# Loading attention's exponent rows in two pairs of batches per chunk instead of all four at once

## The chip, the cores and the metric

The kernel runs on one core of a Trainium2 chip. The metric is the time of one launch in device microseconds (us). A profiled execution gives a span, from the first instruction to the last, and beside it the execution's own time, which is a little longer.

## The reference

Three layers follow one another. The first is an attention with gates (4 batches, 8 heads, 768 tokens, heads of 40); it is written as a recurrence over the tokens:

```python
for t in range(S):
    m_new = np.maximum(f_gate[:, :, t] + m, i_gate[:, :, t])
    f_stab = np.exp(f_gate[:, :, t] + m - m_new)
    i_stab = np.exp(i_gate[:, :, t] - m_new)
    ...
    C = f_stab * C + i_stab * (vt kt^T);  n = f_stab * n + i_stab * kt
    ...
    y[:, :, t] = o * h_tilde / denom
```

(the lines on C and n are shortened here: C is a 40 x 40 state for each batch and head, n its normalizer, o the sigmoid of an output gate). The second layer gives each of the 3072 tokens to one of 8 experts with room for 384 each, by sorted logits of 320 x 8 weights, and runs the expert's two matmuls with a ReLU between them. The third is a matmul pair whose product is multiplied out: (x w_a) * (x w_b), then w_out.

## The kernel before, in words

**Attention by chunks.** The tokens are cut into 6 chunks of 128 (C), and within a chunk the 4 batches are taken in turn. One batch of one chunk, with its 8 heads, is a *unit*; unit u is batch b = u mod 4 of chunk c = u div 4, 24 in all. Within a chunk the recurrence is turned into matmuls: psS holds the scores of keys and queries, psE the exponents, one 128 x 128 square a head, psI what the state gives, psC what is added to the state, psO the output of the chunk's own tokens, psT transposes and logits.

**The exponent rows.** The exponent of token s's share in token t is a sum of a row that depends on s and one that depends on t. Each row is written as three bfloat16 parts, so that a matmul (`exponents`, L398 to L406) of `arow` by `mrow` makes psE. The parts are computed once on VectorE for all tokens, stored to `parts_dram` (L206, L208) and loaded back in the layout of the matmul, chunk by chunk, by `load_rows` (L184 to L189): two loads into arow (for two halves of the heads) and two into mrow, each 3 partitions of 16 (batch, head) rows of 128 tokens. There is one buffer each of arow and mrow, so the loads of chunk c may only begin when the matmuls of chunk c - 1 have read them.

**The order on TensorE** (`chunk`, L436 to L477). For each unit u: psI, psC, the logits of unit u - 2, psO, then the scores of unit u + 1, the exponents of unit u + 2 and the transposes of unit u - 1. So the exponents of chunk c's first unit stand in the last half of chunk c - 1: in unit 4c - 2. TensorE waits there for all four loads of the chunk:

```python
pe.wait_ge(sm["row_in"], 64 * (c + 1))
```

**The order on SyncE** (`chunk`, L193 to L222). SyncE issues attention's input loads in program order, and waits between them. For each unit of a later chunk: wait for the scores of the same batch one chunk ago (s_ready), load `qks` (keys and queries, two loads of 160 KB); wait for psO of that earlier unit (o_ready), load `toks` (keys, values and zeros by tokens, 324 KB). Behind the second batch of the chunk stand the row loads:

```python
if b == 1:
    sp.wait_ge(sm["e_ready"], c * B)
    load_rows(c)
```

that is, when the exponents of all units of the chunk before are through. At the end of a chunk come the output gates of the next (`load_gates`, 640 KB). In the first chunk nothing is waited for but the parts' store and zeroed buffers, and the row loads stand between toks of unit 0 and qks of unit 1.

**The other engines.** ScalarE takes the exponentials of psE (`decay`, L366), issues the loads of `qst`, copies the transposed outputs to `xt` (L358) and once a chunk, behind the decay of its last unit, does a block of its own: a table load, the sigmoid of the next chunk's gates (L332), and an exponential that brings the first table back (L373). GpSimd weighs the values (`wv`, L267), masks decay (L273) and adds up the state. VectorE multiplies scores and decay (`prob`, L591) and does the rest. Chunks 1 to 4 are one loop in the program (`each`), chunks 0 and 5 are written out.

**Behind attention** VectorE searches for the experts' tokens, and SyncE loads an expert's weights when the search has named it (L832 waits for expert_at); then TensorE does the experts and the third layer with few gaps.

Of the kernel before, what the change touches and what calls it, by code (L numbers as in the profile page):

```python
# [16 lines left out]
P = 128  # L17
B, H, S, D = 4, 8, 768, 40
# [14 lines left out]
HALF = 64  # L33
HH = H // 2
# [6 lines left out]
def at_least(eng, sem, value):  # L41

    if not isinstance(value, int) or value > 0:
        eng.wait_ge(sem, value)


def each(eng, n, turn):

    turn(0)
    with eng.Fori(1, n - 1) as i:  # L50
        turn(i)
    turn(n - 1)


def build(nc, qk, tok, ig, fg, w_gate, w1, w2, w_a, w_b, w_out, out, xs, parts):
    with ExitStack() as ctx:
        logit = ctx.enter_context(nc.sbuf_tensor("logit", [P, TILES, E], F32))
        identf = ctx.enter_context(nc.sbuf_tensor("identf", [P, P], F32))

        wa = ctx.enter_context(nc.sbuf_tensor("wa", [P, 5, F2], F32R))  # L60
        wb = ctx.enter_context(nc.sbuf_tensor("wb", [P, 5, F2], F32R))
        second = (wa, wb)
        wab_in = [ctx.enter_context(nc.semaphore(name)) for name in ("wa_in", "wb_in")]
        fixed = search_tensors(nc, ctx)
        with ExitStack() as inner:
            wab_raw = attention(nc, inner, logit, identf, qk, tok, ig, fg, w_gate, w_a, w_b, wab_in, xs, parts, fixed)
        with ExitStack() as inner:
            experts(nc, inner, logit, identf, second, wab_raw, wab_in, w_out, w1, w2, xs, out, fixed)
# [17 lines left out]
def attention(nc, ctx, logit, identf, qk, tok, ig, fg, w_gate, w_a, w_b, wab_in, xs, parts, fixed):  # L86
# [6 lines left out]
    def sem(name):  # L93
        return ctx.enter_context(nc.semaphore(name))
# [66 lines left out]
    a3_ready wrow_sub wrow_exp drow_sub drow_exp ddiag_done gw_mm gw_ready dec_mm dec_ready ident_zero  # L161
    e_ready exp_done i_ready cs_ready t_ready xt_copied s_ready p_done o_ready l_ready l_copied state_added
    state_done i_used o_used den_half den_done r_done scale_done y_ready og_in gate_ready wv_ready wg_zero y_zero
    y_out1 y_out0 row_in parts_out diag_done st_scaled masked mrow_zero made cast_done reloaded""".split()
    sm = {n: sem(n) for n in names}
    qk_in = [sem(f"qk_in{b}") for b in range(B)]
    tok_in = [sem(f"tok_in{b}") for b in range(B)]
    qst_in = [sem(f"qst_in{b}") for b in range(B)]

    block = ctx.enter_context(nc.Block())  # L170

# [3 lines left out]
    @block.sync  # L175
    def _(sp):
        sp.dma_start(gf, fg).then_inc(sm["gates_in"], 16)
        sp.dma_start(gi, ig).then_inc(sm["gates_in"], 16)

        def load_gates(c):  # L180
            sp.dma_start(gate[:, bass.ds(c, 1), :, :].rearrange("p c b n -> p (c b) n"),
                         tok[bass.ds(c, 1), :, :, TOK:TOK + DM].rearrange("c b t n -> t (c b) n")).then_inc(sm["og_in"], 16)

        def load_rows(c):  # L184
            for i, slot, at in ((0, arow, 0), (1, mrow, 3)):
                src = parts[i].rearrange("(h z) k s -> z k h s", z=2)
                for z in range(2):
                    sp.dma_start(slot[z * HALF + at:z * HALF + at + 3, :, :, :].rearrange("k b h t -> k (b h) t"), src[z, :, :, bass.ds(c * P, P)]
                                 ).then_inc(sm["row_in"], 16)  # L189

        load_gates(0)

        def chunk(c):  # L193
            for b in range(B):
                u = c * B + b

                if not isinstance(c, int) or c:
                    sp.wait_ge(sm["s_ready"], u - B + 1)
                for z in range(2):
                    sp.dma_start(qks[b][z * HALF:z * HALF + D, :, :, :],  # L200
                                 qk[bass.ds(c, 1), b, :, :, z * HH:(z + 1) * HH, :].rearrange("c d a h t -> (c d) a h t")
                                 ).then_inc(qk_in[b], 16)
                if isinstance(c, int) and c == 0:
                    if b == 0:
                        sp.wait_ge(sm["a3_ready"], 3)
                        sp.dma_start(parts[0], a3[:, :, :]).then_inc(sm["parts_out"], 16)  # L206
                        sp.wait_ge(sm["m3_ready"], 3)
                        sp.dma_start(parts[1], m3[:, :, :]).then_inc(sm["parts_out"], 16)  # L208
                        sp.dma_start(toks[b][:, 0:TOK], tok[c, b, :, 0:TOK]).then_inc(tok_in[b], 16)
                        sp.wait_ge(sm["parts_out"], 32)  # L210
                        sp.wait_ge(sm["zeroed"], 3 * B)
                        load_rows(0)
                    else:
                        sp.dma_start(toks[b][:, 0:TOK], tok[c, b, :, 0:TOK]).then_inc(tok_in[b], 16)
                else:
                    sp.wait_ge(sm["o_ready"], u - B + 1)
                    sp.dma_start(toks[b][:, 0:TOK], tok[bass.ds(c, 1), b, :, 0:TOK].rearrange("c t n -> (c t) n")).then_inc(tok_in[b], 16)
                    if b == 1:
                        sp.wait_ge(sm["e_ready"], c * B)
                        load_rows(c)  # L220
            if not (isinstance(c, int) and c == C - 1):
                load_gates(c + 1)  # L222
        each(sp, C, chunk)

        sp.wait_ge(sm["y_ready"], (C - 2) * B)
        for i, w in enumerate((w_a, w_b)):
            sp.dma_start(wab_raw[:, i, 0:2, :], w[0:2 * P, :].rearrange("(k p) f -> p k f", p=P)).then_inc(wab_in[i], 16)
            sp.dma_start(wab_raw[0:64, i, 2, :], w[2 * P:DM, :]).then_inc(wab_in[i], 16)
            sp.dma_start(wab_raw[64:P, i, 2, :], w[2 * P:DM, :]).then_inc(wab_in[i], 16)
# [153 lines left out]
    def _(pe):  # L383
# [13 lines left out]

        def exponents(u, c, b):  # L398

            pe.wait_ge(sm["row_in"], 64 * (c + 1))  # L400
            at_least(pe, sm["exp_done"], u)
            for h in range(HH):
                for z in range(2):
                    rows = slice(z * HALF, z * HALF + D)
                    last = pe.matmul(psE[:, z * HH + h, :], arow[rows, b, h, :], mrow[rows, b, h, :], start=True, stop=True)
            last.then_inc(sm["e_ready"], 1)  # L406
# [18 lines left out]
        def logits(v, n):  # L425
# [3 lines left out]
            last.then_inc(sm["l_ready"], 1)  # L429

        exponents(0, 0, 0)
        scores(0, 0, 0)
        exponents(1, 0, 1)

        def chunk(c):
            for b in range(B):  # L436
# [39 lines left out]
                if not last_two:  # L476
                    exponents(u + 2, *after)  # L477
# [1123 lines left out]
```

## Time and profile before

| what | value |
|---|---|
| median of 3 runs | 877.52 us (877.22 to 879.18) |
| the profiled execution, its own time | 874.91 us |
| its span | 873.2 us |
| TensorE (PE) busy | 784.0 us, 90% |
| VectorE (DVE) busy | 600.9 us, 69% |
| ScalarE (ACT) busy | 287.4 us, 33% |
| GpSimd (POOL) busy | 147.9 us, 17% |
| moved by DMA | 66.63 MB |

The profile shows one execution. A row of a timeline gives the start, the duration, the engine, the line of the program and the operation, its output and inputs (numbers of buffers left out), and in square brackets how long the engine stood idle before it and what ended that. PE is TensorE's matmuls, PEld its weight loads; SPq is SyncE's queue, whose rows are the issue of a load and not its transfer. A mean over the span says little on a stage; what a change is worth is read from the stage in which it lies.

### The profile page before, as it was taken

Reading aid. Unit: us, or ns where it says so; the run is one execution under the profiler, and the core shown is the slowest. Engines: PE = TensorE matmul, PEld = TensorE weight load, DVE = VectorE, ACT = ScalarE, POOL = GpSimd, SP = SyncE. Lnnn points to the kernel's source line nnn. Section 1 sums busy time; section 2 is a strip of 40 time slices with the busy share of each in tenths; the row PEclk is TensorE's granted clock in tenths of the full one; section 3 lists DMA queues with packets and bytes.
Section 4 is the critical chain, followed back from the end, with each engine's and each line's share of the span. In section 5 each row is a group of like instructions: output and inputs, shape, how many; then the busy total and the mean of one; then the engine's idle time right before and its main releaser. Section 6 shows DMA issues by size and latency. Waiting matters only on the chain.

```text
span 873.2 us, 16474 instructions
## 1 busy us (share of the span) xinstructions
PE 784.0 (90%) x5794; PEld 728.6 (83%) x5794; DVE 600.9 (69%) x1776; ACT 287.4 (33%) x522; POOL 147.9 (17%) x186
## 2 busy tenths in 40 slices
PE   0999999533899999999999999999999999999995
PEld 0899999422788988988898888988888999999994
DVE  7688898888777866876677677767766783464321
ACT  4334443402333422342234225223422342342221
POOL 6656666101000110110011001100110101011001
PEclk9999999755999999999999999999999999999998
DMA  3867778106002300320040013002200220220000
GB/s 110 238 208 209 211 213 284 52 0 199 25 23 68 90 24 1 105 60 15 0 148 30 0 43 112 23 0 66 89 23 0 81 74 25 65 89 24 1 2 23
DMA packets 51624, 66.63 MB, mean 76 GB/s; under 512 B 6376, under 2 KB 42232, under 8 KB 51576
## 3 DMA queue, kind: packets, MB, share of 16 engines
q1 hardware_dynamic: 37352, 50.31, 19.2%
q10 hardware_dynamic: 11856, 7.87, 3.1%
q0 software_dynamic: 2368, 7.88, 2.7%
q8 instruction: 22, 0.36, 0.2%
q14 instruction: 26, 0.21, 0.1%
HBM read 57.88 MB, written 8.16 MB: 76 GB/s over the span
## 4 chain that ended last, share of the span: by engine, by line
PE 49%; DVE 17%; DMA 5%; ACT 4%; issue 3%; SPq 2%; POOL 1%; DVEq 0%; ACTq 0%
PE acc L893 17%; PE psB L893 16%; PE psA L893 14%; DMA w_raw<-in_w_dram 4%; DVE ab L1430 3%; ACT a_sb L1166 2%; DVE cmp L1190 1%; DVE ab_lo L1435 1%; ACT w_hi L1096 1%; DVE w_lo L1352 1%; DVE at_slot L1328 1%; PE psT L985 1%; DVE w_lo L1348 1%; PE psT L1004 1%; SPq L841 1%
## 5 line engine op out<-in xcount | busy, mean ns | idle before, releaser
L893 PE MATMUL psA<-x_hi,wa 128*128 128x384 f32 x480 | 135.7, 345 | 0.0
L893 PE MATMUL psB<-x_hi,wb 128*128 128x384 f32 x480 | 134.6, 342 | 0.0
L1430 DVE TENSOR_TENSOR ab<-a_sb,psB 128x384 f32<-128x384 f32 x96 | 53.1, 553 | 84.0 <-ACT a_sb L1166 82.9
L1166 ACT COPY a_sb<-psA 128x384 f32<-128x384 f32 x96 | 45.9, 478 | 170.2 <-PE psB L893 170.2
L893 PE MATMUL psA<-x_lo,wa 128*128 128x384 f32 x288 | 99.2, 344 | 0.0
L861 POOL DMA_INDIRECT xg<-xs_dram,idx_g x24 | 24.8, 1032 | 437.9 <-DVE idx_g L1342 433.0
L893 PE MATMUL psB<-x_lo,wb 128*128 128x384 f32 x288 | 97.6, 339 | 0.0
L893 PE MATMUL acc<-wo_hi,ab_hi 128*128 128x320 f32 x288 | 91.5, 318 | 5.0 <-DVE ab_lo L1435 4.9
L893 PE MATMUL acc<-wo_lo,ab_hi 128*128 128x320 f32 x288 | 90.4, 314 | 0.0
L893 PE MATMUL acc<-wo_hi,ab_lo 128*128 128x320 f32 x288 | 89.4, 310 | 0.0
L893 PEld LDWEIGHTS psB<-x_hi,wb 128*128 128x128 f32 x480 | 86.8, 188 | 1.0
L893 PEld LDWEIGHTS psA<-x_hi,wa 128*128 128x128 f32 x480 | 84.1, 188 | 0.0
L1159 ACT CAST ab_hi<-ab 128x384 fp32r<-128x384 f32 x96 | 49.3, 514 | 82.8 <-DVE ab L1430 82.8
L1435 DVE TENSOR_TENSOR ab_lo<-ab,ab_hi 128x384 fp32r<-128x384 f32 x96 | 53.1, 553 | 14.1 <-ACT ab_hi L1159 13.9
L873 POOL DMA_INDIRECT out_dram<-o_sb,idx_s x24 | 25.1, 1044 | 218.6 <-ACT o_sb L1115 213.8
L893 PEld LDWEIGHTS acc<-wo_hi,ab_hi 128*128 128x128 f32 x288 | 54.2, 188 | 8.6 <-DVE ab_lo L1435 7.5
L893 PEld LDWEIGHTS psA<-x_lo,wa 128*128 128x128 f32 x288 | 54.2, 188 | 0.5
L893 PEld LDWEIGHTS psB<-x_lo,wb 128*128 128x128 f32 x288 | 54.1, 188 | 0.4
L893 PEld LDWEIGHTS acc<-wo_lo,ab_hi 128*128 128x128 f32 x288 | 54.3, 188 | 0.0
L893 PEld LDWEIGHTS acc<-wo_hi,ab_lo 128*128 128x128 f32 x288 | 54.2, 188 | 0.0
L471 PE MATMUL psO<-toks,prob 128*128 128x96 f32 x384 | 47.8, 279 | 0.0
L471 PEld LDWEIGHTS psO<-toks,prob 128*128 128x128 f32 x384 | 46.0, 196 | 0.0
(260 smaller groups left out, 1733.7 us busy)
## 6 DMA issues: line engine op xcount, KB each, us to landing
w_raw<-in_w_dram SPq DMA_DIRECT2D x32, 320.0 KB, 3.6
w_raw<-in_w_dram SPq DMA_DIRECT2D x32, 256.0 KB, 3.2
toks<-in_tok_dram SPq DMA_DIRECT2D x24, 324.0 KB, 3.6
qks<-in_qk_dram SPq DMA_DIRECT2D x48, 160.0 KB
w_raw<-in_w_dram SPq DMA_DIRECT2D x64, 64.0 KB, 3.2
gate<-in_tok_dram SPq DMA_DIRECT2D x6, 640.0 KB, 5.5
xs_dram<-y ACTq DMA_DIRECT2D x24, 160.0 KB, 3.6
qst<-in_qk_dram ACTq DMA_DIRECT2D x48, 60.0 KB
```

The costliest lines, as they stand in the source:

```text
L471: last = pe.matmul(psO[:, h * DA:h * DA + NP_], prob[n][:, h, :], toks[b][:, H * D + h * DA:H * D + h * DA + NP_], start=True, stop=True)
L841: sp.dma_start(w1_raw[n][64:P, 2, :], w1e[2 * P:DM, cols_]).then_inc(raw_in[n], 16)
L861: pool.indirect_dma_start(out=xg[:, t, 0:DM], out_offset=None, in_=xrows, in_offset=bass.IndirectOffsetOnAxis(ap=idx_g[:, t:t + 1], axis=0 ...
L873: pool.indirect_dma_start(out=out, out_offset=bass.IndirectOffsetOnAxis(ap=idx_s[:, t:t + 1], axis=0), in_=o_sb[:, t, :], in_offset=None). ...
L893: last = pe.matmul(ps, w, x, start=start, stop=stop)
L985: last = pe.matmul(psG, cmp[:, js, :].rearrange("p j i -> p (j i)"), ohc[:, js, :].rearrange("p j e -> p (j e)"), start=(n == 0), stop=(n ...
L1004: pe.matmul(psF, ones[:, :], full[:, :], start=True, stop=True).then_inc(sm["spread"], 1)
L1096: act.copy(w2_hi[q][:, :, 0:DM], w2_raw[n][:, :, :]).then_inc(sm["w_hi_done"], 1)
L1159: act.copy(ab_hi[g % 2][:, :], ab[g % 2][:, :]).then_inc(sm["ab_hi_ready"], 1)
L1166: act.copy(a_sb[g % 2][:, :], psA[g % 2][:, 0:CAP]).then_inc(sm["a_copied"], 1)
L1430: dve.tensor_tensor(ab[g % 2][:, :], a_sb[g % 2][:, :], psB[g % 2][:, 0:CAP], ALU.mult).then_inc(sm["ab_done"], 1)
L1435: dve.tensor_tensor(ab_lo[g % 2][:, :], ab[g % 2][:, :], f32(ab_hi[g % 2][:, :]), ALU.subtract).then_inc(sm["ab_ready"], 1)
```

## The change

`load_rows` takes a range of batches, and loads only that part of arow and mrow; it is called twice a chunk, for batches 0 and 1 and for batches 2 and 3. Each pair has its own semaphore (`row_in[0]`, `row_in[1]`), and the exponents of a batch wait for its pair's. In a later chunk the loads of a pair stand behind qks of the pair's first unit and wait for the exponents of the same two batches one chunk before; in the first chunk both pairs stand where the one call stood.

```diff
--- before.py
+++ after.py
@@ -161,11 +161,12 @@
     a3_ready wrow_sub wrow_exp drow_sub drow_exp ddiag_done gw_mm gw_ready dec_mm dec_ready ident_zero
     e_ready exp_done i_ready cs_ready t_ready xt_copied s_ready p_done o_ready l_ready l_copied state_added
     state_done i_used o_used den_half den_done r_done scale_done y_ready og_in gate_ready wv_ready wg_zero y_zero
-    y_out1 y_out0 row_in parts_out diag_done st_scaled masked mrow_zero made cast_done reloaded""".split()
+    y_out1 y_out0 parts_out diag_done st_scaled masked mrow_zero made cast_done reloaded""".split()
     sm = {n: sem(n) for n in names}
     qk_in = [sem(f"qk_in{b}") for b in range(B)]
     tok_in = [sem(f"tok_in{b}") for b in range(B)]
     qst_in = [sem(f"qst_in{b}") for b in range(B)]
+    row_in = [sem(f"row_in{n}") for n in range(B // 2)]
 
     block = ctx.enter_context(nc.Block())
 
@@ -181,12 +182,12 @@
             sp.dma_start(gate[:, bass.ds(c, 1), :, :].rearrange("p c b n -> p (c b) n"),
                          tok[bass.ds(c, 1), :, :, TOK:TOK + DM].rearrange("c b t n -> t (c b) n")).then_inc(sm["og_in"], 16)
 
-        def load_rows(c):
+        def load_rows(c, b0, b1):
             for i, slot, at in ((0, arow, 0), (1, mrow, 3)):
                 src = parts[i].rearrange("(h z) k s -> z k h s", z=2)
                 for z in range(2):
-                    sp.dma_start(slot[z * HALF + at:z * HALF + at + 3, :, :, :].rearrange("k b h t -> k (b h) t"), src[z, :, :, bass.ds(c * P, P)]
-                                 ).then_inc(sm["row_in"], 16)
+                    sp.dma_start(slot[z * HALF + at:z * HALF + at + 3, b0:b1, :, :].rearrange("k b h t -> k (b h) t"),
+                                 src[z, :, b0 * HH:b1 * HH, bass.ds(c * P, P)]).then_inc(row_in[b0 // 2], 16)
 
         load_gates(0)
 
@@ -209,15 +210,16 @@
                         sp.dma_start(toks[b][:, 0:TOK], tok[c, b, :, 0:TOK]).then_inc(tok_in[b], 16)
                         sp.wait_ge(sm["parts_out"], 32)
                         sp.wait_ge(sm["zeroed"], 3 * B)
-                        load_rows(0)
+                        load_rows(0, 0, 2)
+                        load_rows(0, 2, B)
                     else:
                         sp.dma_start(toks[b][:, 0:TOK], tok[c, b, :, 0:TOK]).then_inc(tok_in[b], 16)
                 else:
+                    if b % 2 == 0:
+                        sp.wait_ge(sm["e_ready"], u - B + 2)
+                        load_rows(c, b, b + 2)
                     sp.wait_ge(sm["o_ready"], u - B + 1)
                     sp.dma_start(toks[b][:, 0:TOK], tok[bass.ds(c, 1), b, :, 0:TOK].rearrange("c t n -> (c t) n")).then_inc(tok_in[b], 16)
-                    if b == 1:
-                        sp.wait_ge(sm["e_ready"], c * B)
-                        load_rows(c)
             if not (isinstance(c, int) and c == C - 1):
                 load_gates(c + 1)
         each(sp, C, chunk)
@@ -397,7 +399,7 @@
 
         def exponents(u, c, b):
 
-            pe.wait_ge(sm["row_in"], 64 * (c + 1))
+            pe.wait_ge(row_in[b // 2], 64 * (c + 1))
             at_least(pe, sm["exp_done"], u)
             for h in range(HH):
                 for z in range(2):
```

On SyncE, the last chunk (written out; the turns of the loop have the same order), before. s_ready, o_ready and e_ready count scores, psO and exponents that are done; the number behind qks and toks is the batch:

```order
L200 DMA qks0<-in_qk_dram 40x2x512 [waits s_ready]
L217 DMA toks0<-in_tok_dram 128x648 [waits o_ready]
L200 DMA qks1<-in_qk_dram 40x2x512 [waits s_ready]
L217 DMA toks1<-in_tok_dram 128x648 [waits o_ready]
L188 DMA arow<-parts_dram 3x16x128 [waits e_ready]
L188 DMA mrow<-parts_dram 3x16x128 x2
L200 DMA qks2<-in_qk_dram 40x2x512 [waits s_ready]
```

The same place now:

```order
L201 DMA qks0<-in_qk_dram 40x2x512 [waits s_ready]
L189 DMA arow<-parts_dram 3x8x128 [waits e_ready]
L189 DMA mrow<-parts_dram 3x8x128 x2
L222 DMA toks0<-in_tok_dram 128x648 [waits o_ready]
L201 DMA qks1<-in_qk_dram 40x2x512 [waits s_ready]
L222 DMA toks1<-in_tok_dram 128x648 [waits o_ready]
L201 DMA qks2<-in_qk_dram 40x2x512 [waits s_ready]
L189 DMA arow<-parts_dram 3x8x128 [waits e_ready]
L222 DMA toks2<-in_tok_dram 128x648 [waits o_ready]
```

The loads of a chunk's first pair have moved ahead of toks of batch 0, past two toks and one qks; those of the second pair stand behind qks of batch 2 instead of ahead of it. (Each qks is two loads, and each arow two, of which one row is shown.)

On SyncE, the first chunk, before:

```order
L209 DMA toks0<-in_tok_dram 128x648
L188 DMA arow<-parts_dram 3x16x128 [waits zeroed,parts_out]
L188 DMA arow<-parts_dram 3x16x128
L188 DMA mrow<-parts_dram 3x16x128 x2
L200 DMA qks1<-in_qk_dram 40x2x512 x2
```

and now:

```order
L189 DMA arow<-parts_dram 3x8x128 [waits zeroed,parts_out]
L189 DMA arow<-parts_dram 3x8x128
L189 DMA mrow<-parts_dram 3x8x128 x2
L189 DMA arow<-parts_dram 3x8x128 x2
L201 DMA qks1<-in_qk_dram 40x2x512 x2
```

Eight row loads of half the size stand ahead of qks of unit 1 where there were four. On TensorE nothing moves; the wait ahead of the exponents names another semaphore.

## Rows read from the trace of the kernel before

**Rows 1.** The page: TensorE's busy tenths in 40 slices of 21.8 us.
```profile
PE   0999999533899999999999999999999999999995
```

**Rows 2.** Waits of TensorE, 0 to 260 us: total us, times, longest.
```profile
PE psE L405 <- DMA mrow<-parts_dram: 0.9, 1, 0.9
```

**Rows 3.** Timeline of TensorE, 35 to 52 us, units 2 to 4.
```profile
37.46 0.83 PE L454 MATMUL psI<-state,qst 120*128 120x123 f32 x6
...
41.29 1.16 PE L414 MATMUL psS<-qks 40*128 40x128 f32 x16
43.40 0.40 PE L405 MATMUL psE<-mrow,arow 40*128 40x128 bf16 x8 [0.95 <-DMA mrow<-parts_dram]
...
44.11 0.83 PE L454 MATMUL psI<-state,qst 120*128 120x123 f32 x6
...
45.41 0.81 PE L428 MATMUL psT<-wg,xt 128*128 128x96 f32 x6
...
49.64 0.83 PE L454 MATMUL psI<-state,qst 120*128 120x123 f32 x6
```

**Rows 4.** Timeline of TensorE, the next boundary of chunks.
```profile
64.53 1.16 PE L414 MATMUL psS<-qks 40*128 40x128 f32 x16
65.52 0.39 PE L405 MATMUL psE<-mrow,arow 40*128 40x128 bf16 x8
```

**Rows 5.** Timeline of SyncE, issues in chunk 0 and for chunk 1.
```profile
18.54 0.61 SPq L188 DMA_DIRECT2D arow<-parts_dram  x2
19.20 0.64 SPq L188 DMA_DIRECT2D mrow<-parts_dram  x2
...
26.39 0.46 SPq L181 DMA_DIRECT2D gate<-in_tok_dram  x1
27.23 1.79 SPq L200 DMA_DIRECT2D qks<-in_qk_dram  x2
...
38.22 0.68 SPq L188 DMA_DIRECT2D mrow<-parts_dram  x2
```

**Rows 6.** DMA issues from 18 to 46 us: KB each, median us to landing.
```profile
toks<-in_tok_dram SPq DMA_DIRECT2D x6, 324.0 KB, 6.6
gate<-in_tok_dram SPq DMA_DIRECT2D x1, 640.0 KB, 9.6
```

**Rows 7.** Timeline of SyncE, issues for chunk 2.
```profile
50.41 1.85 SPq L200 DMA_DIRECT2D qks<-in_qk_dram  x2
...
53.70 0.36 SPq L217 DMA_DIRECT2D toks<-in_tok_dram  x1
...
60.56 0.71 SPq L188 DMA_DIRECT2D arow<-parts_dram  x2
```

**Rows 8.** Timelines of TensorE, GpSimd and VectorE, units 0 and 1.
```profile
22.82 0.61 PE L405 MATMUL psE<-mrow,arow 40*128 40x128 bf16 x8 [0.50 <-issue]
25.01 0.66 PE L405 MATMUL psE<-mrow,arow 40*128 40x128 bf16 x8
27.01 1.09 POOL L273 TENSOR_SCALAR_AFFINE_SELECT decay<-decay 128x1024 f32<-128x1024 f32 x1
32.46 1.23 DVE L591 TENSOR_TENSOR prob<-psS,decay 128x1024 f32<-128x1024 f32 x1
```

**Rows 9.** Timeline of ScalarE, its block for chunk 1's gates.
```profile
38.03 1.03 ACT L366 ACTIVATE decay<-psE 128x1024 f32<-128x1024 f32 x1
...
43.37 0.20 ACT L373 ACTIVATE reload<-reload 128x1 f32<-128x1 f32 x1
44.31 0.48 ACT L358 COPY xt<-psT 128x384 f32<-128x384 f32 x1 [0.73 <-PE psT L422]
```

**Rows 10.** Waits of SyncE, 0 to 280 us.
```profile
SPq L832 <- DVE expert_at L1274: 45.7, 2, 32.8
...
SPq L217 <- PE psO L471: 38.5, 20, 3.6
```

**Rows 11.** Busy time by engine: stretch, TensorE, weight loads, VectorE, ScalarE, GpSimd, TensorE's granted clock.
```profile
225.00:230.00 5.00, 5.00 (x24) 4.44 (x23) 3.92 (x11) 0.49 (x1) 0.00 (x0) 0.66 0.00 0
```

## The prediction

> **What bounds the kernel now.** I read the page first. Its slices show TensorE at 9 tenths nearly throughout, in attention (the first seven slices) as well as in the experts behind it [rows 1]. A change in attention's loads can therefore count only where TensorE itself stands still for them, or for an engine that they hold up.
>
> So I read TensorE's waits next, over the first 260 us. One row there names a DMA of attention: the exponents' matmuls (psE) waited for mrow once, 0.9 us [rows 2]. Attention has 24 units of work, four in each of six chunks; five chunks come after the first, and only one of them waited.
>
> Then the timeline, to find which. Scores of unit 3 start at 41.29 us, and the exponents of unit 4, chunk 1's first, at 43.40, after 0.95 us of idle matmul time [rows 3]. At the next boundary, where nothing is waited for, the same two starts lie 65.52 - 64.53 = 0.99 us apart [rows 4]. So here the exponents came 43.40 - 41.29 - 0.99 = 1.12 us late. The length of the units says the same: from one psI to the next it takes 44.11 - 37.46 = 6.65 us around the wait and 49.64 - 44.11 = 5.53 us after it, 1.12 us less [rows 3].
>
> Why only there? The last of chunk 1's four row loads was issued by 38.90 us (38.22 + 0.68) [rows 5], and the exponents began 4.5 us later. The DMA engines were crowded then: toks issued between 18 and 46 us took 6.6 us to land in the median, 640 KB of gates 9.6 us [rows 6]. One chunk on, loads issued from 60.56 us on [rows 7] had landed when the exponents came at 65.52.
>
> **The change, part by part.**
>
> *The first pair's loads move up.* For chunk 1 they now stand right behind qks of unit 4, issued from 27.23 us for 1.79 [rows 5]. The wait put ahead of them asks for the exponents of units 0 and 1, done by 25.7 (25.01 + 0.66) [rows 8]: nothing stands in the queue behind it for long. With the later start worked out below, 1.3 us, the four are issued from about 30.3 to 31.8. The trace has no landing for rows alone. From one side the 4.5 us above: they are there at 36.3. From the other the slowest load of this stretch, 9.6 us [rows 6]: 41.4. Both lie before 42.28 (41.29 + 0.99), when TensorE would now want them. I take the first, which is a row load's own, and the wait as gone: **-1.12 us**, with 0.95 (the idle matmul time alone) as the smaller end.
>
> *What is late next there?* TensorE would run 1.12 us earlier from 42.28 on, and the logits of unit 1 would come at 45.41 - 1.12 = 44.29 [rows 3]. They need xt from ScalarE, which is busy with the gates of chunk 1 until 43.57 (43.37 + 0.20) and then copies for 0.48, to 44.05 [rows 9]: 0.24 to spare. So ScalarE's block is the next limit, and it would give no more than 1.12 + 0.24 = 1.36 if TensorE came still earlier.
>
> *Eight row loads at the start instead of four.* Four were issued from 18.54 to 19.84 us [rows 5], so four more push all that follows on SyncE back by 1.3 us: qks and toks of units 1 to 3, the gates of chunk 1, qks of unit 4. Toks of unit 1 go to GpSimd, whose mask for unit 1 ends at 28.10 (27.01 + 1.09); even with the whole 1.3 on it, it ends at 29.4, and VectorE takes it at 32.46 [rows 8]. The gates of chunk 1 land at 26.39 + 9.6 = 36.0, then 37.3; ScalarE gets to them when decay is done, at 39.06 (38.03 + 1.03) [rows 5, 6, 9]. Cost 0; without these covers, of 3.1 and 1.8 us, it would be up to the 1.3. The first exponents want the first four loads only, which keep their place.
>
> *Four more loads in each of five chunks.* Two issues in the loop take 0.68 us [rows 5], so this is 1.4 us more of SyncE per chunk. SyncE waits 38.5 us in all for o_ready [rows 10]. Behind the first pair stand toks of the chunk's first unit: at chunk 2, qks end at 52.26 (50.41 + 1.85), the four loads would end at 53.7, and toks go out at 53.70 now [rows 7]. A slip of 0.2 us at most; these toks are used two units later, 11 us, and land in 6.6 [rows 6]. The second pair only changes places with qks of the chunk's third unit, and toks stand behind both before and after. Cost 0.
>
> *The bytes* stay: twice 3 x 8 x 128 for 3 x 16 x 128. *TensorE* waits as often as before, on another semaphore: 0.
>
> *Passing it on.* Behind attention nothing goes by a fixed time: SyncE waits 45.7 us for the search's choice (expert_at) before it asks for an expert's weights [rows 10]. So 1.12 us earlier at the end of attention is 1.12 us earlier at the end.
>
> **Sum.** -1.12 us: the profiled execution (874.91 us, 873.2 of it span) would be 873.8. It lies 2.6 us under the median of the runs shown, 877.52; from that median I forecast **876.4 us**, 0.13% less. About 0.2%, 1.75 us, is what a measurement of this kernel can tell from no change. By this reckoning the gain is real and too small to be seen.
>
> **A rule against the change.** The first four row loads, issued from 18.54 us on, had all landed when the exponents began at 22.82 [rows 5, 8]: 4.3 us for the four of them. The Trainium skill ("DMA: Bandwidth & Descriptors", sections "Anatomy of one DMA" and "Measured") gives a transfer a fixed cost of about 2.0 us whatever its size and advises against small ones; if that held the queue, four would take 8 us, and the four added at the start would put everything behind them back by as much. By the same section most of it is the wait for the receipt of the write, which can overlap, and the trace agrees with that part, with its 4.3 us.
>
> **The rivals.**
>
> 1. *The clock's dip behind the search falls otherwise.* From 225 to 230 us TensorE is busy throughout, with a mean granted clock of 0.66 [rows 11]: 5 x 0.34 = 1.7 us are lost there against full speed. For it: the profiled execution lies 2.6 us under the median, so executions differ by pieces of this size. Against: no instruction of the change is near, and a shift by 1.1 us can take the dip away or add to it. Without the dip: 876.4 - 1.7 = 874.7. With one more: 878.1. The Trainium skill ("TensorE: Matmul & The Clock Gate", Part 1) says that the moment of the rise differs between runs of one kernel; one trace can't show that.
>
> 2. *The wait stays*, or ScalarE's block takes its place. For that the loads would have to land 11.6 us after the last issue, against 9.6 for the slowest seen. Time: 877.5, no change.
>
> 3. *Slower: chunk 1's gates come too late.* They now stand behind eight row loads. From 39.06 us on, each us that they are late pushes ScalarE's block, xt, the logits of unit 1 and TensorE back [rows 9]. It begins to count at a slip of 3.1 us; I expect 1.3. At 3.1 + 0.24 + 1.12 + 1.75 = 6.2 us it has eaten the gain and lost 0.2%: 879.3 and more. The gates would have to take 14.5 us to land.
>
> **How the numbers follow.** Forecast 0.62 (of it 0.08 that the measured medians, which come from runs between 877.22 and 879.18, fall more than 0.2% apart), clock better 0.17, clock worse 0.06, wait stays 0.10, slower 0.05. Faster by over 0.2%: 0.17 + 0.08 = 0.25. Slower: 0.05 and 0.01 of the clock, 0.06. The rest, 0.69, is within. The range goes from 874.5, the clock's better case, to 878.2, its worse one, and takes in 0.95 as well as 1.12; outside lie the late gates and the tails, under 0.2 in all.
>
> **What would show it.** Right: no wait of psE for mrow, the unit around 37 to 43 us at 5.5 us from psI to psI, chunk 1's row loads on SyncE at 30 to 32 us, the search beginning 1.1 us earlier. Wrong: a wait of TensorE on xt, of ScalarE on the gates, or of GpSimd on toks in the first two chunks; or an end that moves by 2 us or more while attention's end moves by 1.1, which would put the rest behind the search.

## The result, and the profile after

The changed kernel takes 872.32 us in the median of 9 runs (869.96 to 875.09), the kernel before 877.51 in as many (873.30 to 879.18): a ratio of 0.9948, 95% interval 0.9927 to 0.9968. In a second comparison the ratio was 0.9957 (0.9939 to 0.9974). So the change saves about 0.5%, 4 to 5 us, where 0.13% was forecast: right in direction, wrong by a factor of four in size, and outside the range.

The profiled execution of the changed kernel takes 872.32 us, 870.6 of it span; 2.6 us less than the one shown before. The timeline of TensorE around the first boundary, the counterpart of [rows 3]:

```profile
36.48 0.83 PE L456 MATMUL psI<-state,qst 120*128 120x123 f32 x6
...
40.30 1.16 PE L416 MATMUL psS<-qks 40*128 40x128 f32 x16
41.71 0.40 PE L407 MATMUL psE<-mrow,arow 40*128 40x128 bf16 x8 [0.24 <-DMA mrow<-parts_dram]
...
42.42 0.83 PE L456 MATMUL psI<-state,qst 120*128 120x123 f32 x6
...
47.95 0.83 PE L456 MATMUL psI<-state,qst 120*128 120x123 f32 x6
```

The wait is shorter but not gone: 0.24 us of idle matmul time for 0.95, and the exponents are 41.71 - 40.30 - 0.99 = 0.42 us late for 1.12. The unit takes 42.42 - 36.48 = 5.94 us for 6.65. That is 0.7 us. All of it began 1 us earlier besides, at psI 36.48 for 37.46; this comes from psO of unit 0, in the same timeline of the changed kernel and of the kernel before:

```profile
28.27 2.00 PE L473 MATMUL psO<-toks,prob 128*128 128x96 f32 x16
```

```profile
28.26 2.99 PE L471 MATMUL psO<-toks,prob 128*128 128x96 f32 x16
```

The same 16 matmuls start at the same time and run at half speed longer in the one than in the other. Whether the change has a part in this is not shown. Unit 0, from its psI to unit 1's, lasts 6.7 to 7.2 us in the three profiles of the kernel before and 5.9 and 5.8 in the two of the changed one. But it lasts 7.24 us in pair_before_gates below, which has the whole gain in its median, and 5.94 in split_old_place, which has none of it.

SyncE's issues for chunk 1, to be held against [rows 5]:

```profile
27.74 0.42 SPq L182 DMA_DIRECT2D gate<-in_tok_dram  x1
28.55 1.78 SPq L201 DMA_DIRECT2D qks<-in_qk_dram  x2
30.60 0.76 SPq L189 DMA_DIRECT2D arow<-parts_dram  x2
31.54 0.68 SPq L189 DMA_DIRECT2D mrow<-parts_dram  x2
```

The rows are asked for at 30.60 to 32.22 us, 6.7 us earlier than before, and TensorE still waits for them at 41.7: they took 9.5 us to land after the last issue.

At the first gather behind attention (the indirect load of xg) the changed kernel is 205.12 - 203.63 = 1.49 us ahead, at the last store of the output 866.30 - 863.70 = 2.6. The gather, in the kernel before and in the changed one:

```profile
205.12 1.26 POOL L861 DMA_INDIRECT xg<-xs_dram,idx_g  x1 [44.19 <-DVE idx_g L1342]
```

```profile
203.63 1.26 POOL L863 DMA_INDIRECT xg<-xs_dram,idx_g  x1 [44.37 <-DVE idx_g L1344]
```

But neither profile shows where 4 to 5 us in the median should come from. That is what the runs had to find.

### The profile page after: what moved, and what is told of

It is laid out like the page before. It is cut to its first block, busy times and chain, and to the rows that moved or that the text cites. A ratio compares the mean times of both kernels' runs of the same rounds, so it can differ in the third digit from the quotient of the medians.

```text
span 870.6 us, 16530 instructions
## 1 busy us (share of the span) xinstructions
PE 783.4 (90%) x5794; PEld 727.7 (84%) x5794; DVE 601.1 (69%) x1776; ACT 287.8 (33%) x522; POOL 148.2 (17%) x186
## 4 chain that ended last, share of the span: by engine, by line
PE 49%; DVE 17%; DMA 5%; ACT 4%; issue 3%; SPq 2%; POOL 1%; DVEq 0%; ACTq 0%
PE acc L895 17%; PE psB L895 16%; PE psA L895 14%; DMA w_raw<-in_w_dram 4%; DVE ab L1432 3%; ACT a_sb L1168 2%; DVE cmp L1192 1%; DVE ab_lo L1437 1%; DVE w_lo L1354 1%; DVE at_slot L1330 1%; DVE w_lo L1350 1%; PE psT L987 1%; ACT w_hi L1098 1%; PE psT L1006 1%; SPq L843 1%
```

## The experiments

The theories, beside the forecast's. **W** and **S**: TensorE's wait for chunk 1's rows is longer in most executions than in the profile shown, and S adds that a long stop makes the clock fall. **K**: the profiles differ by moments of TensorE's clock that have nothing to do with the change. **Q**: the order of the transfers counts and not TensorE's stop.

One measure is used throughout, the *excess* of units 2 and 3: from psI of unit 2 to psI of unit 4, less 2 x 5.53 us. It is 49.64 - 37.46 - 11.06 = 1.12 us in the profile shown before [rows 3], and 47.95 - 36.48 - 11.06 = 0.41 in the one after. Each execution also has a mean granted clock over its span; the table counts executions at 0.960 and below. A low mean is a coarse sign: it does not say where in the span the clock was low. The kernel before was executed beside the others each time: 18 of its 35 executions were at 0.960 or below beside r_before, r_after, split_old_place and pair_before_gates, 9 of 25 beside stall, stall_busy, before_busy and warm_start, 8 of 29 beside the rest.

| kernel | ratio to before, interval | executions at 0.960 or below | excess in its profile, us |
|---|---|---|---|
| r_before | 1.0004 (0.9983 to 1.0025) | 5 of 12 | 5.66 |
| r_before2 | one execution | 1 of 1 | 5.41 |
| r_after | 0.9957 (0.9939 to 0.9974) | 0 of 12 | 1.23 |
| split_old_place | 1.0023 (1.0001 to 1.0046) | 8 of 12 | 2.25 |
| pair_before_gates | 0.9958 (0.9940 to 0.9977) | 1 of 12 | 0.00 |
| stall | 1.0042 (1.0020 to 1.0064) | 4 of 8 | 8.37 |
| stall_busy | 1.0049 (1.0030 to 1.0068) | 1 of 6 | 6.06 |
| stall_busy16 | 1.0061 (1.0039 to 1.0084) | 3 of 12 | 4.88 |
| before_busy | 1.0015 (1.0003 to 1.0028) | 1 of 12 | 3.87 |
| before_busy8 | 0.9990 (0.9972 to 1.0008) | 0 of 12 | 2.88 |
| warm_start | 0.9994 (0.9979 to 1.0008) | 4 of 12 | 0.09 |
| warm_start42 | 0.9973 (0.9955 to 0.9992) | 6 of 12 | 0.10 |

**r_before** and **r_before2**: the kernel before, unchanged.

> The kernel before, unchanged, timed against itself and profiled once more. Theory W (the gain is the wait for chunk 1's rows, longer in most executions than the 1.12 us that the first profile showed): psE waits for mrow by 2 us or more here. Theory K (TensorE's clock rises and dips at another moment in each execution, and the profiles differ mainly by that): the wait is 0.8 to 1.4 us again, and the starts of unit 1 (32.49) or of the second expert's gather move by 1 to 2 us with the clock. Time against itself: 1.000 within 0.3%.

> The kernel before once more, for a third profile of the wait for chunk 1's rows. W and S: the first profile's 0.95 us was a short one, the second's 2.52 a long one, and this lies at 1.5 or more; a clock fall behind it if it is 2 us or more. If it is under 1.2: the first profile was typical after all, and the median's 4 us need another cause.

The second profile of the kernel before, TensorE's timeline:

```profile
37.79 0.83 PE L454 MATMUL psI<-state,qst 120*128 120x123 f32 x6
...
41.62 1.16 PE L414 MATMUL psS<-qks 40*128 40x128 f32 x16
45.30 0.61 PE L405 MATMUL psE<-mrow,arow 40*128 40x128 bf16 x8 [2.52 <-DMA mrow<-parts_dram]
45.84 0.90 PE L422 MATMUL psT<-identf,y 128*128 128x128 f32 x3
46.53 1.48 PE L454 MATMUL psI<-state,qst 120*128 120x123 f32 x6
47.81 1.44 PE L462 MATMUL psC<-wv,toks 128*120 128x123 f32 x6
...
54.51 0.83 PE L454 MATMUL psI<-state,qst 120*128 120x123 f32 x6
```

The same wait, 2.52 us instead of 0.95. And behind it the groups that take 0.83 and 0.80 us elsewhere take 1.48 and 1.44. The busy times of the same profile (the columns of [rows 11]: the granted clock is the last but two) say why:

```profile
41.00:44.00 3.00, 1.78 (x23) 1.49 (x21) 2.58 (x7) 2.82 (x4) 2.27 (x3) 1.00 0.89 209
44.00:47.00 3.00, 1.70 (x14) 1.51 (x15) 0.84 (x2) 0.22 (x1) 0.00 (x0) 0.63 0.72 223
47.00:50.00 3.00, 3.00 (x16) 3.00 (x16) 1.95 (x3) 1.18 (x2) 1.09 (x1) 0.50 0.24 87
50.00:53.00 3.00, 3.00 (x21) 2.91 (x22) 0.36 (x3) 0.00 (x0) 2.27 (x3) 0.73 0.28 91
```

TensorE stood idle for 2.52 us and its clock fell from 2.4 to 1.2 GHz; 3 x (0.37 + 0.50 + 0.27) = 3.4 us of full speed are missing, that is 6.8 us at half of it. In the profile shown ahead of the prediction these stretches read 1.00. The third profile repeats it:

```profile
37.32 0.83 PE L454 MATMUL psI<-state,qst 120*128 120x123 f32 x6
...
41.15 1.16 PE L414 MATMUL psS<-qks 40*128 40x128 f32 x16
44.81 0.61 PE L405 MATMUL psE<-mrow,arow 40*128 40x128 bf16 x8 [2.50 <-DMA mrow<-parts_dram]
...
46.05 1.48 PE L454 MATMUL psI<-state,qst 120*128 120x123 f32 x6
...
53.79 0.83 PE L454 MATMUL psI<-state,qst 120*128 120x123 f32 x6
```

Its granted clock in the same four stretches reads 0.97, 0.50, 0.50 and 0.89, 6.8 us at half speed again.

So two of three profiles of the kernel before lose 5.4 to 5.7 us at this place, and the one that the forecast rests on loses 1.12. The mean clock tells the same over all executions: in r_before the 5 at 0.960 or below average 880.5 us, the other 7 875.8. With the 35 executed beside them, the 23 low ones average 879.0 us and the other 24 876.3.

**r_after**: the changed kernel, unchanged.

> The changed kernel, unchanged, timed and profiled once more. If the 0.5% is real: ratio 0.992 to 0.997. If it was chance: 0.9975 to 1.000, which is what the 0.7 us of waiting that the profile shows as gone would give (0.999). The rest of the wait for mrow (0.24 us) should be seen again at about that size under W, and unit 1 should begin at another time than 31.51 under K.

The gain is real, and none of the 12 executions (nor of the first 9) has a low clock; K, by which the clock's moments have nothing to do with the change, would have them here as in the kernel before. Its second profile:

```profile
36.64 0.83 PE L456 MATMUL psI<-state,qst 120*128 120x123 f32 x6
...
40.47 1.16 PE L416 MATMUL psS<-qks 40*128 40x128 f32 x16
42.69 0.40 PE L407 MATMUL psE<-mrow,arow 40*128 40x128 bf16 x8 [1.06 <-DMA mrow<-parts_dram]
43.02 0.55 PE L424 MATMUL psT<-identf,y 128*128 128x128 f32 x3
43.40 0.83 PE L456 MATMUL psI<-state,qst 120*128 120x123 f32 x6
...
48.93 0.83 PE L456 MATMUL psI<-state,qst 120*128 120x123 f32 x6
```

1.06 us of waiting, more than the first profile of the kernel before, but the next psI takes 0.83: no fall. The excess is 1.23 us, with 0.41 of the first profile a mean of 0.8; the kernel before has (1.12 + 5.66 + 5.41) / 3 = 4.1. The difference, 3.2 us, a mean of three profiles against one of two, lies within both measured intervals (2.8 to 6.4 and 2.3 to 5.4 us). The clock does not make all of the gain: the 24 executions of the kernel before without a low mean, at 876.3 us, still lie 2.7 us above r_after's average of 873.6. A long wait without a fall, as the next run has it, would be part of that; how the 4 us divide between the wait and the clock is not shown.

**split_old_place**: the split without the move.

```diff
-                    if b % 2 == 0:
-                        sp.wait_ge(sm["e_ready"], u - B + 2)
-                        load_rows(c, b, b + 2)
                     sp.wait_ge(sm["o_ready"], u - B + 1)
...
+                    if b == 1:
+                        sp.wait_ge(sm["e_ready"], c * B)
+                        load_rows(c, 0, 2)
+                        load_rows(c, 2, B)
```

> One part alone: two semaphores and eight half loads, but in the loop both pairs are issued where the old call stood, behind toks of the chunk's second unit. W: the wait for chunk 1's rows stays at 0.5 us or more (only the first pair is needed, but it is issued as late as before), so the ratio is within 0.1% of before, 0.999 to 1.002. If instead the later start of everything on SyncE in chunk 0, or the split itself, makes the gain: 0.995 as in the whole change, with the wait still there.

```profile
40.54 1.16 PE L417 MATMUL psS<-qks 40*128 40x128 f32 x16
43.71 0.40 PE L408 MATMUL psE<-mrow,arow 40*128 40x128 bf16 x8 [2.01 <-DMA mrow<-parts_dram]
```

The wait is back, 2.01 us, and so is the low clock, in 8 of 12 executions. The one profiled, at 874.55 us, is among the fastest of them and has no fall; the median is 879.25. The whole gain is in the place of the loads: the split, the semaphores and the later start of chunk 0 give none of it by themselves.

**pair_before_gates**: the first pair one step earlier still.

```diff
-                    if b % 2 == 0:
+                    if b == 2:
...
             if not (isinstance(c, int) and c == C - 1):
+                sp.wait_ge(sm["e_ready"], c * B + 2)
+                load_rows(c + 1, 0, 2)
                 load_gates(c + 1)
```

> The change, with the first pair's loads one step earlier still: at the end of a chunk, ahead of the next chunk's gates and of qks of its first unit. W: the rest of the wait (0.42 us late in the profile of the change) goes too, so 0.4 us less than the change, ratio to it 0.9995, and at chunk 1 the unit takes 5.53 us from psI to psI. If the loads' landing were not what is late, the unit stays at 5.9.

```profile
41.66 1.16 PE L418 MATMUL psS<-qks 40*128 40x128 f32 x16
42.65 0.39 PE L409 MATMUL psE<-mrow,arow 40*128 40x128 bf16 x8
```

42.65 - 41.66 = 0.99: the wait is gone altogether, and the excess 0.00. In time it is the change's equal (0.9958 and 0.9957); the 0.4 and 1.2 us of excess that the two profiles of the change still have are less than these intervals can tell.

**stall**: the stop without the rows' lateness, on pair_before_gates.

```diff
+            at_least(pe, sm["exp_done"], u)
+            if isinstance(c, int) and c == 1 and b == 0:
+                pe.wait_ge(qk_in[2], 64)
             pe.wait_ge(row_in[b // 2], 64 * (c + 1))
-            at_least(pe, sm["exp_done"], u)
```

> On pair_before_gates, whose rows come early enough that TensorE never waits for them, TensorE is stopped at the same place by another load: ahead of unit 4's exponents it waits until qks of unit 6 have landed, about 2 to 4 us. Theory S (a stop there costs its length and, where it is long, a fall of TensorE's clock to half speed for one or two units in part of the executions): 3 to 6 us more than pair_before_gates, ratio to before 0.998 to 1.003, several executions with a mean clock of 0.960 and less, where pair_before_gates had one of 12. Theory Q (the gain came from the order of the transfers, and a stop costs its own length): 2 to 4 us more, mean clock 0.961 to 0.964 throughout.

```profile
40.62 1.16 PE L420 MATMUL psS<-qks 40*128 40x128 f32 x16
47.37 0.61 PE L411 MATMUL psE<-mrow,arow 40*128 40x128 bf16 x8 [5.59 <-issue]
47.91 0.90 PE L428 MATMUL psT<-identf,y 128*128 128x128 f32 x3
48.60 1.48 PE L460 MATMUL psI<-state,qst 120*128 120x123 f32 x6
```

The stop is longer than meant, 5.59 us, and the clock falls behind it again: psI takes 1.48 us. With the rows in place from the start, a stop alone takes the gain away and more, and 4 of 8 executions have a low clock where pair_before_gates, executed at another time, had 1 of 12. Q has no place for the fall. The median alone does not refute Q: pair_before_gates' 0.9958 and 5.59 us of stop make 1.0022, just inside stall's interval. What speaks against it more is where the time goes. From psI of unit 4 to the first gather it takes 155.3 to 156.3 us in thirteen of the fourteen profiles (157.0 in warm_start42's), whatever the order of the loads: what a kernel gains or loses before the gather lies ahead of unit 4's psI.

**stall_busy**, **stall_busy16**: the same stop, filled with 24 and with 16 matmuls.

```diff
             if isinstance(c, int) and c == 1 and b == 0:
+                for i in range(16):
+                    pe.matmul(psE[:, i % H, :], identf[:, :], identf[:, :], start=True, stop=True)
                 pe.wait_ge(qk_in[2], 64)
```

> The same stop, filled: 24 matmuls of the identity into psE, overwritten afterwards, about 3 us, between the scores and the wait. Transfers, waits and the moment of the exponents are those of stall. S: the clock does not fall any more (mean clock 0.961 to 0.964), so 1 to 3 us less than stall in the median. Q: the same time as stall, within 0.2%.

> stall_busy with 16 matmuls, 3.84 us, instead of 24, which took 5.6 us and filled the whole stop, in some executions perhaps more than it. S: 1 to 2 us less than stall's 1.0042, so 1.002 to 1.003, mean clock 0.961 and above in nearly all executions, and unit 3 at 5.5 us in the profile (7.62 in stall's). Q: as stall.

```profile
42.92 3.84 PE L407 MATMUL psE<-identf 128*128 128x128 f32 x32
47.69 0.40 PE L413 MATMUL psE<-mrow,arow 40*128 40x128 bf16 x8 [0.93 <-DMA qks<-in_qk_dram]
48.02 0.55 PE L430 MATMUL psT<-identf,y 128*128 128x128 f32 x3
48.41 0.83 PE L462 MATMUL psI<-state,qst 120*128 120x123 f32 x6
```

The exponents begin as late as in stall, 47.69 us, and psI takes 0.83: kept busy, TensorE keeps its clock, in both profiles (1.00 from 41 to 53 us). There the first gather comes at 209.41 and 209.71 us, for 212.55 in stall's. The medians do not follow: 1.0049 and 1.0061 for stall's 1.0042, with intervals that overlap. Where S expected 1 to 3 us less, nothing was seen. The 24 matmuls may outlast the stop in some executions; of the 16, three executions took 880.95 to 885.37 us at a low clock, and no profile shows what happened there. As a test of the price this pair is inconclusive.

**before_busy**, **before_busy8**: the kernel before, with 16 and with 8 such matmuls ahead of the wait for the rows.

```diff
-            pe.wait_ge(sm["row_in"], 64 * (c + 1))
             at_least(pe, sm["exp_done"], u)
+            if isinstance(c, int) and c == 1 and b == 0:
+                for i in range(8):
+                    pe.matmul(psE[:, i % H, :], identf[:, :], identf[:, :], start=True, stop=True)
+            pe.wait_ge(sm["row_in"], 64 * (c + 1))
```

> The kernel before, with 16 such matmuls (about 2 us) between the scores of unit 3 and the exponents of unit 4; rows and transfers as before. S: executions with a mean clock of 0.957 to 0.960 (5 of 12 before) become rare, median 1 to 2 us lower than before although nothing is loaded earlier: ratio 0.997 to 0.999. Q: 1.000 to 1.002, since two microseconds of work stand in the way and the rows come no earlier.

> before_busy again with half the filling: its 16 matmuls took 3.84 us (0.24 each), so that the exponents came no earlier than 46.25 us. With 8, 1.9 us, they are over at about 44.3, before the rows land in an execution with a long wait (45.3 in r_before's profile). S: the clock does not fall in attention (at most 2 of 12 executions at a mean clock of 0.960 or less), and the time is 0.5 to 2 us under the kernel before, ratio 0.997 to 1.000, though no load is earlier. Q: 1.000 to 1.001 with as many low-clock executions as before.

```profile
40.61 1.16 PE L417 MATMUL psS<-qks 40*128 40x128 f32 x16
41.70 2.05 PE L403 MATMUL psE<-identf 128*128 128x128 f32 x16
44.48 0.40 PE L408 MATMUL psE<-mrow,arow 40*128 40x128 bf16 x8 [0.72 <-DMA mrow<-parts_dram]
44.81 0.55 PE L425 MATMUL psT<-identf,y 128*128 128x128 f32 x3
45.19 0.83 PE L457 MATMUL psI<-state,qst 120*128 120x123 f32 x6
```

The rows land as late as ever, the exponents are 44.48 - 40.61 - 0.99 = 2.88 us late, more than in r_before's profile; yet the next unit runs at full speed, and no execution of 12 has a low clock, where 8 of 29 of the kernel before had one beside it (with the same share in both, none of 12 would come about once in twenty times). That is the fall taken away, with the loads and their lateness left as they were. The time, 0.9990, leans the right way and its interval holds 1.000. With 16 matmuls (3.84 us) the low clock was rare too, 1 of 12 for 9 of 25, but the exponents, at 46.25 us, came later than the rows, and the time rose to 1.0015 (1.0003 to 1.0028) where S expected 0.997 to 0.999: a miss.

**warm_start**, **warm_start42**: 60 and 42 matmuls of the identity ahead of attention's first, on pair_before_gates.

```diff
         pe.wait_ge(sm["ident_zero"], 2)
+        for i in range(42):
+            pe.matmul(psS[:, i % H, :], identf[:, :], identf[:, :], start=True, stop=True)
         pe.wait_ge(sm["wrow_exp"], 1)
```

> On pair_before_gates: 60 matmuls of the identity into psS, overwritten later, from about 9 us on, before attention's first matmul; left out is nothing. In all profiles so far unit 0 ran at half speed and unit 1 began at 31.35 to 32.85 us. If TensorE's work before 20 us holds the clock up: unit 0 from psI to psI at 5.0 us or less, unit 1 before 31, 1 to 3 us less than pair_before_gates, ratio to before 0.993 to 0.995. If the clock falls again in the gap around 21 us: the same as pair_before_gates, 0.996.

> warm_start with 42 matmuls instead of 60: these took 0.25 us each, so that the first of attention's matmuls began at 24.35 instead of 20.08 and the gain in unit 0 was lost again. With 42 they end at about 19.9. If the clock is then up: first exponents at 22.8, unit 0 at 24.7, unit 1 at 30.3 or before, 2 to 3 us less than pair_before_gates: ratio to before 0.992 to 0.995. If it falls again before 22.8 us: 0.996, as pair_before_gates.

Two misses. The 60 ended at 24.4 us and delayed what they were to speed up. The 42 ended at 20.6; TensorE then had 2 us with little to do, and from 22 to 30 us its clock was mostly at the lower level:

```profile
22.00:30.00 8.00, 7.55 (x57) 7.39 (x58) 2.48 (x5) 2.05 (x2) 2.99 (x4) 0.57 0.73 191
```

Neither beats the change; nor does any other version here. The 42 also show how coarse the count is: 6 of 12 executions have a low mean, and the one profiled, at 0.958, lost its clock there and not at the boundary, where its excess is 0.10 us.

## Why the prediction was wrong

**The step that failed is the first term of the sum, -1.12 us.** It was read off one execution, and priced as the length of a wait. The path was the right one, and the direction came out for the reason given; the size was wrong in both its parts. The exponents are 1.12, 2.69 (45.30 - 41.62 - 0.99) and 2.67 us (44.81 - 41.15 - 0.99) late in three profiles; and behind the two long waits the clock fell, a cost that the term did not have, and the next unit took 7.98 and 7.74 us for 5.53. Where the term had 1.12 us, the profiles lose 4.1 us on average, and 0.8 after the change. The prediction had two signs of it in hand. It noted that the profiled execution lies 2.6 us under the median, and carried the term over to the median unchanged. And it looked for the spread in the clock, but in rival 1, behind the search, where TensorE had been seen idle, and not at the stop that the change removes, where [rows 3] showed 0.95 us of idling with no fall.

**The landing was mis-sized as well.** Between 4.5 us and 9.6 I took the first. The rows landed 9.5 us after the last issue in the first profile of the changed kernel and 10.5 in the second (42.69 - 32.20), beyond the upper end. The 4.5 was the shortest of the kernel before, too: in r_before they took 6.08 us (45.30 - 39.22), in r_before2 6.05 (44.81 - 38.76). Why the landing differs between executions of one kernel is not shown. What 6.7 us of earlier issue gave is therefore a shorter wait, short enough to keep the clock, and not none. Rival 2, in which the wait stays, came nearer to this than the forecast, though not in its time, 877.5 us.

**Issue times** were right: rows at 30.60 to 32.22 (30.3 to 31.8 expected), the gates and qks of unit 4 on SyncE 1.3 us later than before. **The covers held, narrowly.** GpSimd waited for toks of unit 1, which the prediction had named as a sign of being wrong; it cost nothing, for the mask ended at 29.54 (28.45 + 1.09), against 29.4 reckoned, and VectorE took it at 31.48:

```profile
27.77 0.73 POOL L269 TENSOR_TENSOR wv<-toks,gw 128x328 f32<-128x328 f32 x1 [1.39 <-DMA toks<-in_tok_dram]
28.45 1.09 POOL L275 TENSOR_SCALAR_AFFINE_SELECT decay<-decay 128x1024 f32<-128x1024 f32 x1
```

The gates of rival 3 landed 11.3 us after their issue at 27.74, at 39.04, so 3.0 us later than before; the prediction had it count from 3.1. There was more to spare than that: the table load ahead of the sigmoid began at 38.68, before they landed, and the sigmoid only at 39.97. ScalarE's block was not held up by them: it ended and xt went on at once, 42.67, in time for the logits at 43.73:

```profile
38.68 1.28 ACT L334 ACT_TABLE_LOAD   x1 [0.60 <-issue]
...
39.97 1.27 ACT L334 ACTIVATE gate<-gate 128x1280 f32<-128x1280 f32 x1
...
42.56 0.20 ACT L375 ACTIVATE reload<-reload 128x1 f32<-128x1 f32 x1
42.67 0.46 ACT L360 COPY xt<-psT 128x384 f32<-128x384 f32 x1
```

**The rule on small transfers** did not show: eight loads at the start took 1.3 us more of SyncE, and the first exponents begin at 22.82 us in both profiles. The section of the Trainium skill that the prediction cites for its 2.0 us, "Anatomy of one DMA", describes transfers that GpSimd issues; these are SyncE's. split_old_place, which has all the extra loads, is at 1.0023 with an interval from 1.0001; whether the loads or a longer wait at the same place make these 0.2% is open. The other page named, "TensorE: Matmul & The Clock Gate", has the cost that the first term lacked: the Trainium skill says there (Part 1, "HAM oscillation") that gaps in which TensorE waits for DMA let the clock fall again, with a cost of its own beside the wait. In r_before's profile the trace agrees with the fall, with 0.50 from 47 to 50 us; the page ties it to longer gaps than the 2.52 us here, and there the measurement decides. The prediction did not weigh it at this place, where [rows 3] showed none.

**Passing it on** held: 1.7 us at psI of unit 4 (49.64 - 47.95) are 1.49 at the first gather. Behind it the experts' part moves by itself: r_before2 and r_before, one kernel, are 0.31 us apart at the first gather (209.91 and 210.22) and 3.0 at the last store (870.00 and 873.04). The 1.1 us that the changed kernel gains there are no more than that. An end that moves by 2 us or more had been named as a sign of something behind the search, and rival 1 fits that part of the profile: the dip of [rows 11] is missing in the changed kernel's, where 225 to 230 us reads 1.00. It reads 1.00 in r_before2's too, so the kernel before can lack the dip as well; and split_old_place, which differs from the change only in the place of the loads, has none of the gain in its median.

What stays open: the price of the fall alone was seen in profiles (2.2 to 2.5 us of the next unit) and in how often the clock is low, not in a time of its own; the four runs that filled a gap show none in their medians.

## What to carry to other kernels

A stop of TensorE costs its length and can cost the clock behind it: here it fell behind stops of 2.50, 2.52 and 5.59 us and not behind those of 0.95, 1.06 and 2.01. Look at a wait in more than one execution before pricing it at what one profile shows. Where the profiled execution lies well under the median, it may lack something that the median has; the place that the change touches is the first to look at. And a load issued earlier need not land earlier by as much: issued 6.7 us ahead, the rows landed 0.7 to 3.6 us ahead (41.71 and 42.69 us, for 43.40 to 45.30).

## What the runs showed of the hardware that was not expected

Idling of 2.5 us went with about 6.8 us at half clock in two profiles of the kernel before, idling of 2.01 us in split_old_place's with none. In before_busy8's, where matmuls that nobody reads stood in the gap, there was none again, and none of 12 executions had a low mean clock. The first matmul groups of unit 0 take about twice their time in nearly every profile (psI 1.64 us for 0.83) while the granted clock of that stretch reads 1.00; in warm_start42's psI takes the same 1.64 us and the column reads 0.50. So the column can read full where the durations do not. And row loads of 6 KB each (3 x 8 x 128 of two bytes) took 9.5 to 10.5 us to land in the changed kernel, as long as loads of 324 KB: toks issued from 18 to 46 us have a median of 8.3 and 8.8 us in the same two profiles.
